# Attention scores in quarters of the TensorE array, four at once, with the queries stored without zero blocks

### What does this kernel compute?

```python
scores = scale * np.matmul(q, k.transpose(0, 1, 3, 2))      # q, k, v: (4, 8, 576, 64)
mask = pos[:, None] // 64 >= pos[None, :] // 64
attn = softmax(np.where(mask, scores, -1e9))
x = np.matmul(attn, v)                                      # -> (2304, 512)
h = x @ w_in                                                # 512 x 1024
solu = h * softmax(h)
x = ((solu - mean) / sqrt(var + 1e-6) * g_ln) @ w_out       # 1024 x 512
h = x @ w2_in                                               # 512 x 2048
out = (h * tanh(softplus(h))) @ w2_out                      # 2048 x 512
```

### What was edited?

The queries are kept as plain `[heads x 64, columns]` tiles without zero blocks, so they are split by one ScalarE and one GpSimd instruction for a tile, where there were two each, and four clearing instructions at the start go. A score matmul now takes one head and one block: 64 rows (the head's partitions) by 64 columns (the query block). In the tiles of two blocks, from unit 8 on (`in_quarters`), the four of a term (2 blocks x 2 heads) are issued one after another to the four quarters of the array; for the second block the heads change places in the output rows, so that each of the four has a quarter of its own, and the value matmuls pick their columns accordingly. The early units and the fifth tile issue the two heads of one block, in two quarters on the diagonal. The scores of both blocks of a unit are reported together at its end. All nominal times are other ones.

```diff
--- before.py
+++ after.py
...
 def s_place(u, i):
 
-    return 512 * (u % 2) + 256 * i if place(u)[1] < 2 else 512 * i
+    return 512 * (u % 2) + 256 * i if u < EARLY else 512 * i
+
+
+def in_quarters(u):
+
+    return u >= EARLY and place(u)[1] < 4
+
+
+def row_half(u, i, h):
+
+    return 1 - h if in_quarters(u) and i else h
...
-E_LEN = 32.8
-M_START = 41.1
-UNIT_AT = (-0.6, 0.1, 0.9, 2.7, 6.2, 6.3, 9.4, 10, 12.9, 15.7, 18.3, 22.5, 26, 29, 31.7, 39.9)
-UNITS_IN = {8: (2.4, 29.4), 10: (1.2, 32), 12: (1.2, 30.5)}
+E_LEN = 33.1
+M_START = 41.8
+UNIT_AT = (-1.3, -0.1, 1.7, 1.9, 4.4, 6.2, 8.4, 9.1, 12.7, 16.1, 19, 22.3, 26.3, 30.1, 34.7, 40.7)
+UNITS_IN = {8: (3.1, 30.7), 10: (1.2, 31.7), 12: (1.2, 31.4)}
...
-        q_hi = sb("q_hi", [P, 2, PAIRS, 2, 2, BLOCK], F16)
-        q_lo = sb("q_lo", [P, 2, PAIRS, 2, 2, BLOCK], F16)
+        q_hi, q_lo = sb("q_hi", [P, 2, PAIRS * P], F16), sb("q_lo", [P, 2, PAIRS * P], F16)
...
-                wait(sp, q_lo_done, 2 * (a - 1))
+                wait(sp, q_lo_done, a - 1)
...
             def q_low(a):
-                tile, z = a % 5, a % 2
-                n = queries(tile)
+                z, n = a % 2, PAIRS * queries(a % 5)
                 wait(pool, s_done, subs(4 * (a - 1)) if a > 1 else 0)
-
-                if a:
-                    pool.wait_ge(norm_done, subs(4 * (a - 1) + 2))
-                for h in range(2):
-                    rows = slice(DH * h, DH * (h + 1))
-                    pool.wait_ge(q_hi_done, 2 * a + h + 1)
-                    if h:
-                        pool.wait_ge(q_lo_done, 2 * a + 1)
-                    if n == P:
-                        pool.tensor_tensor(q_lo[rows, z, :, :, h], q_raw[rows, z].rearrange("r (p b n) -> r p b n", p=PAIRS, b=2),
-                                           q_hi[rows, z, :, :, h], ALU.subtract).then_inc(q_lo_done, 1)
-                    else:
-                        pool.tensor_tensor(q_lo[rows, z, :, 0, h], q_raw[rows, z, 0:PAIRS * BLOCK].rearrange("r (p n) -> r p n", p=PAIRS),
-                                           q_hi[rows, z, :, 0, h], ALU.subtract).then_inc(q_lo_done, 1)
-                pool.wait_ge(q_lo_done, 2 * (a + 1))
+                pool.wait_ge(q_hi_done, a + 1)
+                pool.tensor_tensor(q_lo[:, z, 0:n], q_raw[:, z, 0:n], q_hi[:, z, 0:n], ALU.subtract).then_inc(q_lo_done, 1)
...
-            pool.wait_ge(const_dve, 5)
+            pool.wait_ge(const_dve, 1)
...
-                    pe.wait_ge(q_lo_done, 2 * (u // 4 + 1))
+                    pe.wait_ge(q_lo_done, u // 4 + 1)
                 if b == 0 and tile == 0:
                     pe.wait_ge(k_lo_done, p // 2 + 1)
                 elif tile == (0 if b else 2):
                     pe.wait_ge(k_lo_done, keys_split(4 * b + p))
-                short, by_block = tile < 2, 2 <= tile < 4 and 2 <= place(u - 1)[1] < 4
-                for i, blk in enumerate(blocks):
+                by_block = in_quarters(u) and in_quarters(u - 1)
+                n = queries(tile) // len(blocks)
+                for i in range(len(blocks)):
                     if by_block:
                         pe.wait_ge(exp_done, subs(u - 1) + i + 1)
                     elif i == 0:
-                        wait(pe, exp_done, subs(u - 1 if short and place(u - 1)[1] < 2 else u) if u else 0)
-                    at = s_place(u, i)
-                    n = width(blk)
-                    for lo, hi in [(0, min(n, 512))] + [(512, n)] * (n > 512):
+                        wait(pe, exp_done, subs(u - 1 if u < EARLY else u) if u else 0)
+
+                for group in ([range(len(blocks))] if in_quarters(u) else [[i] for i in range(len(blocks))]):
+                    for lo, hi in [(0, 512)] + [(512, SEQ)] * (tile == 4):
                         for term, (qq, kk) in enumerate(((q_hi, k_hi), (q_lo, k_hi), (q_hi, k_lo))):
-                            mm = pe.matmul(scores[:, at + lo:at + hi], qq[:, z, p, i].rearrange("r h n -> r (h n)"),
-                                           kk[:, p, lo:hi], start=(term == 0), stop=(term == 2), skip_group_check=True)
-                    if not short:
-                        mm.then_inc(s_done, 1)
-                    elif i:
-                        mm.then_inc(s_done, 2)
+                            for i in group:
+                                last = min(width(blocks[i]), hi)
+                                for h in range(2):
+                                    rows, c = slice(DH * h, DH * (h + 1)), row_half(u, i, h)
+                                    at = s_place(u, i)
+                                    mm = pe.matmul(scores[BLOCK * c:BLOCK * (c + 1), at + lo:at + last],
+                                                   qq[rows, z, queries(tile) * p + n * i:queries(tile) * p + n * (i + 1)],
+                                                   kk[rows, p, lo:last], start=(term == 0), stop=(term == 2),
+                                                   skip_group_check=True)
+                mm.then_inc(s_done, len(blocks))
...
-                            of = pp[:, z, 2 * c:2 * c + 2, cols] if tile < 4 else pp[:, z, c, cols]
+                            halves = pp[:, z].rearrange("r s (h n) -> r (s h) n", h=2)
+                            if tile == 4:
+                                of = pp[:, z, c, cols]
+                            elif in_quarters(u):
+                                of = halves[:, 4 * c + h:4 * c + 4 - h:3 - 2 * h]
+                            else:
+                                of = halves[:, 4 * c + h:4 * c + 4:2]
...
-                    dve.wait_ge(s_done, subs(u) + (2 if tile < 2 else i + 1))
+                    dve.wait_ge(s_done, subs(u + 1))
...
-            for qq in (q_hi, q_lo):
-                for h in range(2):
-                    dve.memset(qq[DH * h:DH * (h + 1), :, :, :, 1 - h].rearrange("r z p b n -> r (z p b) n"), 0.0).then_inc(const_dve, 1)
...
             def q_high(a):
-                tile, z = a % 5, a % 2
-                n = queries(tile)
+                z, n = a % 2, PAIRS * queries(a % 5)
                 act.wait_ge(q_in[z], 16 * (a // 2 + 1))
                 wait(act, s_done, subs(4 * (a - 1)) if a > 1 else 0)
-                for h in range(2):
-                    rows = slice(DH * h, DH * (h + 1))
-                    if n == P:
-                        act.activation(q_hi[rows, z, :, :, h], q_raw[rows, z].rearrange("r (p b n) -> r p b n", p=PAIRS, b=2),
-                                       ACT.Copy).then_inc(q_hi_done, 1)
-                    else:
-                        act.activation(q_hi[rows, z, :, 0, h], q_raw[rows, z, 0:PAIRS * BLOCK].rearrange("r (p n) -> r p n", p=PAIRS),
-                                       ACT.Copy).then_inc(q_hi_done, 1)
+                act.activation(q_hi[:, z, 0:n], q_raw[:, z, 0:n], ACT.Copy).then_inc(q_hi_done, 1)
 
             def exps(u, i):
                 b, tile, p = place(u)
                 blk = blocks_of(tile)[i]
-                act.wait_ge(max_done, subs(u) + (2 if tile < 2 else i + 1))
+                act.wait_ge(max_done, subs(u) + (2 if u < EARLY else i + 1))
...
```

More of the change, by code:

```diff
@@ L138 @@
 FIRST_UNIT = (0, 16, 28, 36, 46, 54, 64, 72, 80)
-E_LEN = 32.8
-M_START = 41.1
-UNIT_AT = (-0.6, 0.1, 0.9, 2.7, 6.2, 6.3, 9.4, 10, 12.9, 15.7, 18.3, 22.5, 26, 29, 31.7, 39.9)
-UNITS_IN = {8: (2.4, 29.4), 10: (1.2, 32), 12: (1.2, 30.5)}
+E_LEN = 33.1
+M_START = 41.8
+UNIT_AT = (-1.3, -0.1, 1.7, 1.9, 4.4, 6.2, 8.4, 9.1, 12.7, 16.1, 19, 22.3, 26.3, 30.1, 34.7, 40.7)
+UNITS_IN = {8: (3.1, 30.7), 10: (1.2, 31.7), 12: (1.2, 31.4)}
 UNIT_STEPS = [
[L144 to L149, removed]
+    {"pad": -0.4, "max": -0.2, "exp": (1.2, 1.4), "invert": 1.5, "norm": 2, "turn": (3.4,), "high": 1, "low": 1.3,
+        "value": 2.1, "x_high": 0, "x_low": 0.9, "q_high": 0.1, "q_low": 3.5},
+    {"pad": 5.7, "max": 0.3, "exp": (1.3, 1.3), "invert": 1.6, "norm": 5.7, "turn": (4.3, 6.1), "high": 0.1,
+        "low": 0.4, "value": 3.3, "x_high": 0.3, "x_low": 2.3, "q_high": -5.7, "q_low": 4.8},
+    {"pad": -3.2, "max": 1.2, "exp": (1.3, 1.5), "invert": 1.9, "norm": -1.6, "turn": (4.1, 6.1), "high": 0.3,
+        "low": 0.7, "value": 2.2, "x_high": 1.5, "x_low": 1.9, "q_high": -3.9, "q_low": 1},
@@ L150 @@
 ]
 K_SPLIT = 4.4
[L152 to L155, removed]
+V_SPLIT = 3
+SI_FIRST = (10.3, 16.4)
+LT_FIRST = (25.9, 25.8, 27.4, 30.9)
+SO_FIRST = 30.2
 SI_AT = (-0.4, 4.9)
[L157 to L160, removed]
+LT_AT = (14.6, 14.1, 16.8, 20.4)
+SO_AT = 20.3
+MO_AT = (8.2, 8.4, 9.8, 10.2, 11.6, 12.9, 13, 15, 15.8, 17, 17.8, 27.8, 30.2, 31.2, 33.9, 48.6)
@@ L161 @@
+OUT_AFTER = (0, -1.2)
 LN_CHAIN = [
-    {"h1_max": 1.1, "softmax_exp": 0.4, "weigh": 2.4, "squares": 3.9, "variance": 4.1, "root": 4.2, "norm_ln": 6.6},
-    {"h1_max": -0.6, "softmax_exp": 1, "weigh": 2.1, "squares": 3, "variance": 3.1, "root": 3.5, "norm_ln": 4.3},
```

(24 more changed lines are left out.)

### What does the profiler show before the change?

How to read it: one execution, slowest core, us unless ns; L and a number is a source line. 1 busy time by engine, 2 the same in 40 slices (tenths; PEclk the granted TensorE clock), 3 DMA queues, 4 the chain that set the end, 5 groups by cost and what they waited for, 6 DMA issues and landing times.

```text
span 776.9 us, 15472 instructions
## 1 busy us (share of the span) xinstructions
PE 745.3 (96%) x6400; PEld 516.4 (66%) x6400; DVE 373.3 (48%) x780; ACT 388.1 (50%) x842; POOL 186.9 (24%) x278
## 2 busy tenths in 40 slices
PE   2868999999999999999999999999999999999998
PEld 1536785778567765777577757785678567766773
DVE  6797659542554248323743267335532563234120
ACT  5676766454554545354545454444554553443240
POOL 7776502630132004520122014400220121000000
PEclk9998999999999999999999999999999999999999
DMA  7644401102000002102000002100000000000000
GB/s 263 194 153 155 158 1 45 38 30 75 1 24 20 15 3 60 43 3 82 1 28 2 28 1 63 42 14 1 22 3 14 1 1 15 16 1 14 1 14 28
DMA packets 16118, 32.46 MB, mean 42 GB/s; under 512 B 1968, under 2 KB 5552, under 8 KB 16048
## 3 DMA queue, kind: packets, MB, share of 16 engines
q1 hardware_dynamic: 16048, 31.47, 12.4%
HBM read 26.74 MB, written 4.72 MB: 40 GB/s over the span
## 4 chain that ended last, share of the span: by engine, by line
PE 92%; ACT 2%; POOL 1%; DVE 1%; issue 0%; POOLq 0%
PE banks L728 24%; PE banks L709 24%; PE banks L690 12%; PE banks L666 11%; PE banks L608 7%; PE banks L623 6%; PE banks L642 5%; PE banks L679 2%; POOL prob L513 1%; ACT WH L966 0%; ACT prob L940 0%; DVE pT_lo L791 0%; ACT pT_hi L950 0%; POOL q_lo L529 0%; DVE stat L843 0%
## 5 line engine op out<-in xcount | busy, mean ns | idle before, releaser
L513 POOL TENSOR_SCALAR prob<-prob,rinv 128x64 f32<-128x64 f32 (+8 forms) x144 | 84.9, 601 | 442.7 <-DVE rinv L785 437.3
L709 PE MATMUL banks<-x2T_hi,WH 128*128 128x256 f16 x576 | 157.2, 273 | 0.0
L709 PE MATMUL banks<-x2T_lo,WH 128*128 128x256 f16 x576 | 157.0, 273 | 0.0
L709 PE MATMUL banks<-x2T_hi,WL 128*128 128x256 f16 x576 | 157.0, 273 | 0.0
L950 ACT ACTIVATE pT_hi<-banks 128x512 f16<-128x512 f32 (+2 forms) x128 | 64.4, 503 | 143.5 <-PE banks L623 143.2
L791 DVE TENSOR_TENSOR pT_lo<-banks,pT_hi 128x512 f16<-128x512 f32 (+2 forms) x128 | 73.0, 571 | 101.4 <-ACT pT_hi L950 100.7
L728 PE MATMUL banks<-WH,gT_hi 128*128 128x512 f16 x288 | 109.4, 380 | 0.0
L728 PE MATMUL banks<-WH,gT_lo 128*128 128x512 f16 x288 | 109.2, 379 | 0.0
L728 PE MATMUL banks<-WL,gT_hi 128*128 128x512 f16 x288 | 109.2, 379 | 0.0
L876 DVE SCALAR_TENSOR_TENSOR gT_lo<-gbuf,gT_hi 128x512 f16<-128x512 f32 x72 | 49.7, 690 | 119.4 <-ACT gT_hi L1023 119.3
L779 DVE TENSOR_REDUCE nmax<-banks 128x1 f32<-128x64 f32 (+8 forms) x144 | 65.6, 485 | 47.8 <-PE banks L608 47.0
(11 more groups left out here) (89 smaller groups left out, 1311.1 us busy)
## 6 DMA issues: line engine op xcount, KB each, us to landing
w_raw<-w SPq DMA_DIRECT2D x20, 512.0 KB, 4.8
out<-osb SPq DMA_DIRECT2D x18, 256.0 KB, 2.0
q_raw<-q SPq DMA_DIRECT2D x16, 256.0 KB, 2.8
k_raw<-k SPq DMA_DIRECT2D x12, 288.0 KB, 3.1
v_raw<-va SPq DMA_DIRECT2D x12, 256.0 KB, 2.8
solu<-w SPq DMA_DIRECT2D x2, 512.0 KB, 6.2
ln_raw<-w SPq DMA_DIRECT2D x2, 512.0 KB, 4.9
k_raw<-k SPq DMA_DIRECT2D x4, 160.0 KB, 5.1
```

The source lines that it names most:

```text
L513: pool.tensor_scalar(of, of, rinv[:, u % 2, i:i + 1], S_X, ALU.mult, ALU.mult).then_inc(norm_done, 1)
L709: mm = pe.matmul(banks[:, MI_BANK[n % 2], G * j:G * (j + 1)], w2i(b, c, m), (x2T_hi, x2T_lo)[a][:, c], start=(c == 0 and i == 0), stop=(c ...
```

### What were the times without the change?

| | before |
|---|---|
| median of 3 runs | 778.04 us (775.8 to 779.32) |
| the profiled execution | 778.69 us, span 776.9 us |
| TensorE matmul busy | 745.3 us, 96% |
| ScalarE / VectorE / GpSimd busy | 388.1 (50%) / 373.3 (48%) / 186.9 us (24%) |
| the chain that ended last | TensorE 92%, of it the scores' line 7% of the span |
| granted TensorE clock | 0.993 on average |

### Did it help?

The edit saved 0.5% of the run time.

The changed kernel takes 773.82 us (median of 17 runs, 772.78 to 776.05) against 778.04 us (17 runs, 775.8 to 780.28): ratio 0.995, 95% interval 0.9938 to 0.9962. The forecast of 777 us was 3.2 us too high; the time lies in its range of 767 to 792.

A forecast was written before the change was run, and what follows sets the result against it. TensorE was taken to bound the kernel nearly everywhere after the loading stage; 15.6 us saved by overlap and 15.4 us added by shape switches cancel, part of 1.5 us at the start survives: 777 us, range 767 to 792.

The forecast's parts named there:

- the order of the work: Whole kernel: the new nominal times reorder the work and may give or take 5 us.
- Overlap: TensorE scores of paired blocks: four quarters stream at once, a pair costs only its wider block, saving 15.6 us.
- Switches: Score units on TensorE: going into another array shape and out costs 0.24 us each, 15.4 us for 64 units.
- Sum of the saturated part: The 64 units after the loading stage: 15.6 us saved by overlap and 15.4 us added by switches cancel.
- First score earlier: Kernel start: one instruction each for the low queries' halves brings the first score forward 1.5 us, of which part survives.
- The start: Up to about 100 us, during weight loading and the first 16 units: TensorE work saved or added counts nothing.
- The slower side: Score quarters in different row halves don't overlap: nothing saved, ninth block doubles (16 units x 0.72 us), about 804 us.

### Why was the prediction right, and where it was short?

The change made the kernel 0.5% faster, 773.82 us against 778.04. Two things make up the 4.2 us. The new code with the old nominal times (the numbers that sort each engine's list of work) took 776.78 us, 1.3 us less than before; the new times on top of it brought 3.0 us more. The main cause that the code brings so little: the overlap of four quarters saves some 15 us of TensorE's time, and changing the shape of the array for every score unit takes some 13 us back.

The forecast was 777 us for a sum that held only the code, with the order of the work as an unknown of 5 us either way. The code by itself met it (776.78 us). That the whole came out faster by just over 0.5% (0.54, interval 0.38 to 0.62) is the new order's doing, on which the forecast took no side.

- **Overlap.** The forecast took it that two blocks cost only the wider one, 15.6 us for the 48 units of pairs in the saturated part. With both blocks of a pair kept on the same two quarters, and all else as in the changed kernel, the time was 790.07 us, 16.25 us more; 14.9 us of that lay behind the first matmul of the second layer (701.43 against 686.56 us). The Trainium skill, "TensorE: Matmul & The Clock Gate", Part 3, says that matmuls on different tiles of the array run concurrently; this trace agrees (four matmuls, 448 and 512 columns, in 0.21 us, the pace of a single one).
- **Switches.** The forecast priced going into another shape and out again from the value matmuls of the kernel before, 0.24 us, 15.4 us for 64 units. With the old scores cut into column halves, which saves no streaming and adds only the switches, the kernel took 793.8 us, 15.7 us more; behind the same point it was 13.2 us, 0.21 us a unit, and at most 0.23 if the whole difference between medians and traces is put there. The term was 1 to 2 us too large. The Trainium skill, "TensorEngine Tiling (Array Packing)", Key Properties, says that a change of tiling mode drains TensorE, without a price; the trace agrees in that a gap of 0.09 us stands on entry and another on exit.
- **Sum of the saturated part.** -14.9 + 13.2 = -1.7 us by the two experiments, and about -1.9 us in the trace of the change (687.61 to 686.56 us, with one value step of 0.8 us more in it). The latter holds the new order too: the new code in the old order was only 0.95 us shorter there (686.66 us). The forecast had -0.2.
- **First score earlier.** Forecast 1.5 us, of which a part survives; the trace has 7.98 to 6.35 us. With the first query tile split by two instructions again, the first score started at 7.5 us and the time was 774.43 us: 0.6 us more by the medians, not beyond noise, and 1.1 us by the traces.
- **The start.** Here the forecast was short: it set the start at nothing but the earlier first score. By the traces about 3.5 of the 5.4 us between the spans came from there (89.29 to 84.94 us up to the second layer, less the 0.8 us of work that moved out). The new code with the old order already had 2.85 us of it (86.44 us). It also held that TensorE work saved or added there counts nothing; with the pairs not overlapping the start was 1.2 us longer, and with the old scores in column halves 1.2 us too (90.48 against 89.29 us). In the first of these the granted clock was also higher (0.98 against 0.92), so the size is rough.
- **Order.** The old code with the new times took 784.41 us. The old split of the low queries, two instructions of 2.44 us together behind a normalisation, was then on TensorE's path: behind the start TensorE waited 4.5 us for it in two places and then worked at a granted clock of 0.50 for 5.8 us after the longer of the two waits. The new code has neither the second instruction nor that wait. So the new times pay only with the new code.
- **The slower side.** Quarters in different row halves that don't overlap, 804 us, did not happen.

What stays open: which of the new times bring the 3.0 us, and where. New times for the start with the old steps inside the layers gave 783.9 us, 10.2 us of the loss in a spoilt start and 1.5 behind it, and so don't tell. The two traced executions, with the old times and with the new, are only 1.6 us apart: an estimated 0.7 us ahead of the second layer and 0.9 behind it, with equal work. Why the start shortens by 2.85 us with the code alone, when the first score comes 1.6 us earlier, was not tested either.

### What carries over to other kernels?

Packing small matmuls into quarters of the array pays only by what the packed stretch saves beyond its two switches of shape: here 0.57 us saved against 0.21 at the widest unit, but 0.08 against 0.21 at the narrowest. (Quarters for the wide units alone were not tried.) Read the price of a switch from any place where the kernel already changes shape, start to start between the full-array neighbours, since busy time hides it. Where one engine is saturated from some point on, divide the traces at that point: here a spoilt order lost 10.2 us ahead of that point and 1.5 behind. Count the instructions on either side before comparing: the part behind took 686.6 and 686.7 us with the new and the old order of the same code, but the new one has a value step of some 0.8 us more in it.

### What did the runs show of the hardware?

Two quarters on the diagonal, in different row halves, that write to the same PSUM bank in different partitions ran at full pace too: in the ninth block three terms of two matmuls of 512 columns went from 278.38 to 279.05 us in the trace of the changed kernel, 0.24, 0.21 and 0.22 us.

```profile
278.07 0.38 PE L672 MATMUL banks<-WL,xTh 128*128 128x512 f16 x1
278.38 0.40 PE L609 MATMUL banks<-k_hi,q_hi 64*64 64x512 f16 x2
278.62 0.38 PE L609 MATMUL banks<-k_hi,q_lo 64*64 64x512 f16 x2
278.83 0.38 PE L609 MATMUL banks<-k_lo,q_hi 64*64 64x512 f16 x2
279.05 0.19 PE L609 MATMUL banks<-k_hi,q_hi 64*64 64x64 f16 x2
```

And an idle stretch of 3.1 us on TensorE near 136 us, in the old code with the new times, was followed by 5.8 us at a granted clock of 0.50, the 1.2 GHz level, so that by estimate the stall cost about twice its length (3.1 + 2.9 us).
